# Attention in two halves of the batches over all heads, with the first pair's operands spread over the second half

**Profile.** One profiled execution on the slowest core, in us unless ns is written; L12 is line 12 of the kernel. 1 busy time (PEld: TensorE's weight loads), 2 busy tenths in 40 slices (PEclk: granted clock), 3 DMA queues, 4 the chain that ended last, 5 costly groups with the idle time before them and its releaser, 6 DMA issues.

```text
span 1986.5 us, 31780 instructions
## 1 busy us (share of the span) xinstructions
PE 1952.4 (98%) x11251; PEld 1795.5 (90%) x11251; DVE 1242.0 (63%) x1893; ACT 854.4 (43%) x1545; POOL 629.5 (32%) x829
## 2 busy tenths in 40 slices
PE   6899999999999999999999999999999999999999
PEld 6899999999889889998889988999888998899988
DVE  6887787887876456554455555655446655465553
ACT  5755555555344334443344433444334443344431
POOL 6521212112333333333333333333333333333330
PEclk9999999999999999999999999999999999999999
DMA  9622222233422112221522211222152221122211
GB/s 211 134 62 69 59 67 62 65 128 128 159 82 73 58 63 74 74 69 59 197 83 72 70 61 63 74 73 70 58 195 86 71 70 61 63 74 73 69 58 42
DMA packets 118204, 167.80 MB, mean 84 GB/s; under 512 B 33392, under 2 KB 66672, under 8 KB 118128
## 3 DMA queue, kind: packets, MB, share of 16 engines
q1 hardware_dynamic: 98288, 113.42, 19.0%
q0 software_dynamic: 18240, 52.97, 8.3%
q10 hardware_dynamic: 1600, 0.39, 0.1%
HBM read 151.01 MB, written 15.73 MB: 84 GB/s over the span
## 4 chain that ended last, share of the span: by engine, by line
PE 77%; DVE 8%; ACT 4%; DMA 3%; issue 3%; POOL 3%; SPq 1%; ACTq 0%; DVEq 0%; POOLq 0%
PE ps L1579 12%; PE ps L1581 12%; PE ps L1580 12%; PE ps L1706 12%; PE ps L1707 12%; PE ps L1705 12%; DMA up_raw<-in_moe_w 2%; PE ps L1652 2%; PE ps L1653 2%; PE ps L1654 2%; DVE up_lo L1082 1%; DVE up_lo L1087 1%; ACT up_hi L729 1%; POOL up_raw L613 1%; DMA up_raw<-in_moe_w_in 1%
## 5 line engine op out<-in xcount | busy, mean ns | idle before, releaser
L1579 PE MATMUL ps<-set_b,up_hi 128*128 128x384 f32 x1456 | 489.4, 336 | 5.5 <-ACT kept L763 2.2
L1581 PE MATMUL ps<-set_b,up_lo 128*128 128x384 f32 x1456 | 487.1, 335 | 0.0
L1580 PE MATMUL ps<-set_b,up_hi 128*128 128x384 f32 x1456 | 486.9, 334 | 0.0
L588 POOL DMA_DIRECT2D up_raw<-in_moe_w x276 | 200.3, 730 | 450.5 <-DVE up_lo L1087 418.6
L1579 PEld LDWEIGHTS ps<-set_b,up_hi 128*128 128x128 f32 x1456 | 273.4, 188 | 11.8 <-ACT kept L763 3.3
L1580 PEld LDWEIGHTS ps<-set_b,up_hi 128*128 128x128 f32 x1456 | 273.4, 188 | 2.9
L1581 PEld LDWEIGHTS ps<-set_b,up_lo 128*128 128x128 f32 x1456 | 273.3, 188 | 0.0
L1302 DVE SCALAR_TENSOR_TENSOR acc<-ps,P,acc 128x512 f32<-128x512 f32 x126 | 94.6, 750 | 281.9 <-PE ps L1707 281.9
L725 ACT ACTIVATE up_hi<-up_raw 128x768 fp32r<-128x768 f32 x120 | 101.2, 843 | 365.6 <-DMA up_raw<-in_moe_w 313.0
L607 POOL TENSOR_TENSOR up_raw<-up_raw 128x256 f32<-128x256 f32 x120 | 90.2, 752 | 429.4 <-DVE up_lo L1082 429.2
L1705 PE MATMUL ps<-dn,h 128*128 128x512 f32 x576 | 224.4, 390 | 1.4 <-DVE dn L1092 1.4
(11 more groups left out here) (134 smaller groups left out, 3413.3 us busy)
## 6 DMA issues: line engine op xcount, KB each, us to landing
dn_raw<-in_moe_w SPq DMA_DIRECT2D x192, 256.0 KB, 2.6
up_raw<-in_moe_w POOLq DMA_DIRECT2D x92, 256.0 KB, 3.1
up_raw<-in_moe_w POOLq DMA_DIRECT2D x184, 128.0 KB, 2.8
dn_raw<-in_moe_w_out SPq DMA_DIRECT2D x48, 256.0 KB, 2.7
xs<-ring SPq DMA_DIRECT2D x28, 384.0 KB, 2.9
set_b<-xs SPq DMA_DIRECT2D x12, 768.0 KB, 5.6
up_raw<-in_moe_w_in SPq DMA_DIRECT2D x24, 256.0 KB, 2.7
up_raw<-in_moe_w_in SPq DMA_DIRECT2D x48, 128.0 KB, 2.7
```

The lines of the kernel that those rows point to most:

```text
L588: pool.dma_start(up_raw[:, at * 256:at * 256 + width].rearrange("p (k f) -> p k f", f=128), w1_v[ds(e, 1), :, kt, f * 128:(f + 1) * 128].r ...
L1579: nc.tensor.matmul(dst, ah, bh, start=first and kt == 0, stop=False, skip_group_check=True)
L1580: nc.tensor.matmul(dst, ah, bl, start=False, stop=False, skip_group_check=True)
L1581: last = nc.tensor.matmul(dst, al, bh, start=False, stop=kt == 1, skip_group_check=True)
```

**Starting point.**

| what | value |
|---|---|
| time, median of 3 runs | 1989.9 us (1989.68 to 1991.76) |
| the profiled execution's own time | 1988.14 us |
| its span in the profile | 1986.5 us |
| TensorE busy (matmul) | 1952.4 us, 98% |
| VectorE busy | 1242.0 us, 63% |
| ScalarE busy | 854.4 us, 43% |
| GpSimd busy | 629.5 us, 32% |
| granted TensorE clock | 1.0 |

**Reference program.**

```python
# q, k, v: (4, 8, 576, 64), float32
q_c, k_c, v_c = (t.reshape(B, H, S // 64, 64, D) for t in (q, k, v))
scores = q_c @ k_c.transpose(0, 1, 2, 4, 3) / sqrt(D)
attn = softmax(scores, axis=-1)                      # max subtracted, 1e-9 added to the sum
x = (attn @ v_c).reshape(B, H, S, D).transpose(0, 2, 1, 3).reshape(B * S, H * D)   # (2304, 512)

h = x @ w_in                                         # (512, 2048)
x = (h - tanh(h)) @ w_out                            # (2048, 512)

P = exp(x @ w_gate - max)                            # (2304, 8)
for _ in range(8):
    P /= P.sum(1, keepdims=True) + 1e-9
    P /= P.sum(0, keepdims=True) + 1e-9
    P *= N / E
out = sum(P[:, e:e+1] * (maximum(x @ w1[e], 0) @ w2[e]) for e in range(8))
```

**Modification.** The order of the steps becomes batches 0 and 1 for all four head pairs, then batches 2 and 3 for all four, so pair 0's tokens are complete after eight steps. The tails are loaded for two batches at a time into one buffer for each head pair (four buffers instead of two), with a semaphore for each head pair and half; they need not wait for a buffer any longer, and these loads stand in 14 consecutive steps instead of six. The order of pair 0's pieces, and the steps in which ScalarE and VectorE make them, are new: all are made within the loop, by step 17. The second weight load (`UP_LOADS`) moves from step 15 to 12, and the mixing and splitting of the first two sets of weights (`MIX_AT`, `up_plain_*`, `up_mixed_*`) moves by one or two steps; `up_plain_hi(1, 1)` moves into step 17.

```diff
--- before.py
+++ after.py
@@ -25,8 +25,8 @@
     HP = H // 2
     STEPS = HP * B
 
-    STEP = [(j, b) for j in range(HP // 2) for b in range(B)]
-    STEP += [(j, b) for part in (range(0, 2), range(2, B)) for j in range(HP // 2, HP) for b in part]
+    BATCHES = (range(0, 2), range(2, B))
+    STEP = [(j, b) for part in BATCHES for j in range(HP) for b in part]
     KD = D // 128
     KF = F // 128
     TOK = 384
@@ -141,7 +141,7 @@
         q_in = [carve(FULL).rearrange("p (c h) -> p c h", h=128) for _ in range(3)]
         k_in = [carve(FULL).rearrange("p (c h) -> p c h", h=128) for _ in range(3)]
 
-        tail_in = [carve(B * 128).rearrange("p (b x) -> p b x", b=B) for _ in range(2)]
+        tail_in = [carve(B * 128).rearrange("p (b x) -> p b x", b=B) for _ in range(HP)]
 
         turned_sb = [carve(3 * S).rearrange("p (x s) -> p x s", x=3) for _ in range(2)]
         prob = [carve(NPAIR * 128) for _ in range(2)]
@@ -249,7 +249,7 @@
         gate_loaded = sem("gate_loaded")
         q_loaded = [sem("q_loaded0"), sem("q_loaded1")]
         k_loaded = [sem(f"k_loaded{x}") for x in range(3)]
-        tail_loaded = [sem("tail_loaded0"), sem("tail_loaded1")]
+        tail_loaded = [[sem(f"tail_loaded{part}{j}") for j in range(HP)] for part in range(2)]
         q_paired = sem("q_paired")
         v_loaded = [sem(f"v_loaded{x}") for x in range(3)]
         turned = sem("turned")
@@ -376,8 +376,8 @@
             return ap.rearrange("p (k c) -> p k c", k=2)
 
 
-        X0_ORDER = [(B11, 0), (T1, 0), (B11, 1), (T1, 1), (B21, 0), (B22, 0), (T2, 0), (B21, 1), (T3, 0), (T4, 0),
-                    (B22, 1), (T2, 1), (T3, 1), (T4, 1)]
+        X0_ORDER = [(B11, 0), (B11, 1), (T1, 0), (B21, 0), (T1, 1), (B22, 0), (T2, 0), (B21, 1), (B22, 1), (T3, 0),
+                    (T2, 1), (T4, 0), (T3, 1), (T4, 1)]
         X0_ADDS = [(o, kt) for o, kt in X0_ORDER if o in (T1, T2, T3, T4)]
 
         def x0_src(o, kt):
@@ -392,11 +392,12 @@
 
 
 
-        UP_LOADS = (4, 15)
-        MIX_AT = {6: ((0, 0),), 7: ((0, 1),), 9: ((0, 2),), 10: ((0, 3),), 16: ((1, 0),), 17: ((1, 1),)}
-        TAILS_AT = {1: (1, 0), 2: (1, 1), 5: (2, 0), 6: (2, 1), 8: (3, 0), 9: (3, 1)}
-        HI_AT = {5: ((B11, 0),), 7: ((T1, 0),), 9: ((B11, 1),), 11: ((T1, 1),), 13: ((B21, 0),), 14: ((B22, 0),),
-                 15: ((T2, 0), (B21, 1)), 16: ((T3, 0), (T4, 0), (B22, 1)), 17: ((T2, 1), (T3, 1))}
+        UP_LOADS = (4, 12)
+        MIX_AT = {6: ((0, 0),), 7: ((0, 1),), 8: ((0, 2),), 9: ((0, 3),), 14: ((1, 0),), 15: ((1, 1),)}
+        TAILS_AT = {i: (i // 8 + (i % 8) // 6, (i // 2 + 1) % 4, i % 2) for i in range(14)}
+        HI_AT = {5: ((B11, 0),), 7: ((B11, 1),), 8: ((T1, 0),), 9: ((B21, 0),), 10: ((T1, 1),), 11: ((B22, 0),),
+                 12: ((T2, 0), (B21, 1)), 13: ((B22, 1), (T3, 0)), 14: ((T2, 1),), 15: ((T4, 0),), 16: ((T3, 1),),
+                 17: ((T4, 1),)}
 
 
         SET_AT = {0: (X1, 0), 1: (X1, 1), 4: (X2, 0), 5: (X2, 1), 7: (Y0, 0), 8: (Y0, 1),
@@ -437,12 +438,12 @@
                                  k[b, 2 * j + h, 0:FULL, :].rearrange("(c p) d -> p c d", p=128)
                                  ).then_inc(k_loaded[i % 3], 16)
 
-            def load_tails(j, x, src):
-                wait(sp, turned, B * (j - 1))
+            def load_tails(part, j, x, src):
+                bs = slice(BATCHES[part].start, BATCHES[part].stop)
                 for h in range(2):
-                    sp.dma_start(tail_in[j % 2][x * CH:(x + 1) * CH, :, h * HD:(h + 1) * HD],
-                                 src[:, 2 * j + h, FULL:S, :].rearrange("b p d -> p b d")
-                                 ).then_inc(tail_loaded[j % 2], 16)
+                    sp.dma_start(tail_in[j][x * CH:(x + 1) * CH, bs, h * HD:(h + 1) * HD],
+                                 src[bs, 2 * j + h, FULL:S, :].rearrange("b p d -> p b d")
+                                 ).then_inc(tail_loaded[part][j], 16)
 
             def load_up(u, n, of, quads):
 
@@ -489,15 +490,15 @@
                                      ).then_inc(row_loaded[row], 16)
 
             load_q(0)
-            load_tails(0, 0, q)
+            load_tails(0, 0, 0, q)
             for i in range(STEPS):
                 if i:
                     load_k(i)
                 if i + 1 < STEPS:
                     load_q(i + 1)
                 if i in TAILS_AT:
-                    j, x = TAILS_AT[i]
-                    load_tails(j, x, (q, k)[x])
+                    part, j, x = TAILS_AT[i]
+                    load_tails(part, j, x, (q, k)[x])
                 if i in UP_LOADS:
                     load_up1(0, UP_LOADS.index(i))
             sp.dma_start(wg[:, :, :], w_gate.rearrange("(k p) e -> p k e", p=128)).then_inc(gate_loaded, 16)
@@ -903,25 +904,25 @@
                 act.dma_start(k_in[0][:, :, h * HD:(h + 1) * HD],
                               k[0, h, 0:FULL, :].rearrange("(c p) d -> p c d", p=128)).then_inc(k_loaded[0], 16)
             for h in range(2):
-                act.dma_start(tail_in[0][CH:2 * CH, :, h * HD:(h + 1) * HD],
-                              k[:, h, FULL:S, :].rearrange("b p d -> p b d")).then_inc(tail_loaded[0], 16)
+                act.dma_start(tail_in[0][CH:2 * CH, 0:2, h * HD:(h + 1) * HD],
+                              k[0:2, h, FULL:S, :].rearrange("b p d -> p b d")).then_inc(tail_loaded[0][0], 16)
             for s in range(STEPS + 2):
                 if s >= 5:
                     store_x(s - 5)
                 x0_his(HI_AT.get(s, ()))
-                if s == 8:
+                if s == 6:
                     up_plain_hi(0, 0)
-                elif s == 12:
+                elif s == 10:
                     up_mixed_hi(0, 0)
+                elif s == 17:
+                    up_plain_hi(1, 1)
                 if s >= 2:
                     exp_scores(s - 2)
                 copy_turned(s)
 
 
-            up_plain_hi(1, 1)
             keep_p1(0, 0)
             store_x(STEPS - 3)
-            x0_his([(T4, 1)])
             keep_p5(0)
             copy_turned(STEPS + 2)
             up_mixed_hi(1, 1)
@@ -1350,42 +1351,48 @@
             for s in range(2, STEPS + 2):
                 shift(s - 2)
 
-                if s in (5, 9):
-                    x0_low(B11, s // 9)
-                elif s in (6, 10):
-                    x0_t1(s // 10)
-                elif s in (7, 11):
-                    x0_low(T1, s // 11)
+                if s == 5:
+                    x0_low(B11, 0)
+                elif s == 6:
+                    up_plain_lo(0, 0)
+                elif s == 7:
+                    x0_t1(0)
+                    x0_low(B11, 1)
                 elif s == 8:
-                    up_plain_lo(0, 0)
+                    x0_low(T1, 0)
+                elif s == 9:
+                    x0_t1(1)
+                    x0_low(B21, 0)
+                elif s == 10:
+                    x0_low(T1, 1)
+                    up_mixed_lo(0, 0)
+                elif s == 11:
+                    x0_t2(0)
+                    x0_low(B22, 0)
                 elif s == 12:
-                    up_mixed_lo(0, 0)
+                    x0_low(T2, 0)
+                    x0_t3(0)
+                    x0_low(B21, 1)
                 elif s == 13:
-                    x0_low(B21, 0)
+                    x0_t2(1)
+                    x0_low(B22, 1)
+                    x0_low(T3, 0)
                 elif s == 14:
-                    x0_low(B22, 0)
-                    x0_t2(0)
+                    x0_t4(0)
+                    x0_low(T2, 1)
                 elif s == 15:
-                    x0_t3(0)
-                    x0_t4(0)
-                    x0_low(T2, 0)
+                    x0_t3(1)
+                    x0_low(T4, 0)
                 elif s == 16:
-                    x0_low(B21, 1)
-                    x0_t2(1)
-                    x0_t3(1)
+                    x0_t4(1)
+                    x0_low(T3, 1)
                 elif s == 17:
-                    x0_low(T3, 0)
+                    x0_low(T4, 1)
                 normalise(s - 2)
 
 
-            x0_low(T4, 0)
-            x0_low(B22, 1)
             up_plain_lo(1, 1)
-            x0_t4(1)
-            x0_low(T2, 1)
-            x0_low(T3, 1)
             make11(0)
-            x0_low(T4, 1)
             up_mixed_lo(1, 1)
             gate11(0, 0)
             rest11(0, 0)
@@ -1529,13 +1536,13 @@
                     pe.wait_ge(q_paired, s + 1)
                     pe.wait_ge(k_loaded[s % 3], 32 * (s // 3 + 1))
                     j, b = STEP[s]
-                    pe.wait_ge(tail_loaded[j % 2], 64 * (j // 2 + 1))
+                    pe.wait_ge(tail_loaded[b // 2][j], 64)
                     for c in range(RUN):
                         nc.tensor.transpose(T_ps[:, 0, :].rearrange("p (t c) -> p c t", c=RUN)[:, c, :],
                                             q_in[s % 3][:, c, :], ident)
                     for c in range(RUN):
```

(2 more changed lines are left out.)

**Estimate beforehand.** No engine alone was taken to bound attention, with VectorE the limit late and TensorE holding the kernel afterwards. Terms -1.2 - 1.8 + 1.0 - 0.5 = -2.5 us gave 1987.4 us, range 1984.3 to 1991.3.

**After the run.** Change in run time: +0.17%.

The changed kernel took 1994.05 us (median of 17 runs, 1990.0 to 1997.66) against 1990.06 us for the kernel before (17 runs beside them). The ratio is 1.0017, 95% interval 1.001 to 1.0025: slower by 3.4 us (2.0 to 5.0), a small change that is clear of the noise.

A forecast was written before the change was run, and what follows sets the result against it.

The forecast's parts named there:

- The tails were booked as a gain of 0.5 us: In the crowded DMA stretch, tails moving in smaller transfers, some later, were to bring relief of perhaps 0.5 us.
- the strongest way to the other side: SyncE issuing: half of eight added tail steps delayed 1.2 us each, giving 1992.2 us; chance of slower 0.10.
- 1.2 us won in the crowded late step: Late attention step with three pair 0 subtractions: 5.20 us between row maxima should become 4.0, gaining 1.2 us.
- 1.0 us charged for the crowd in the middle: Steps 12 and 13, now three subtractions each, with VectorE just 3.4 us free in 40 to 60 us: 1.0 us lost.
- 1.8 us won behind the loop: Behind the loop, most of TensorE's waits for VectorE's low parts and ScalarE's store should go, gaining 1.8 us.

**Why the prediction was wrong.**

The forecast was 1987.4 us, 2.5 us faster; the kernel took 1994.05 us, 3.4 us slower by the ratio (1.0017), outside the range of 1984.3 to 1991.3.

**The main cause: the second weight load was moved in front of keys that the next step needs, in an issue queue that the tail loads had filled.** With that load put back from step 12 to 15 (and its mixing and splitting with it) the kernel took 1989.46 us, ratio to the kernel before 0.9992 (0.9982 to 1.0002), where the change has 1.0017 (1.001 to 1.0025). It is the only single reversal whose interval is clear of that of the change. The chain of waits of the changed kernel shows the path: three issues of the weight load from 56.07 to 57.74 us, then the keys of step 13, landing 5.15 us after their issue, and TensorE idle for 2.76 us. With the load put back that wait was 0.98 us, while the time from the start of the keys' issue to TensorE's start on them was no shorter (6.55 us, 6.33 in the changed kernel), so it was the place in the queue that counted, not the bytes of the load. And with the load left in step 12, but the queue relieved of the tail issues from step 6 on, the steps around it lost nothing (16.77 us from step 11 to 15 instead of 17.85).

The same move put the split of these weights (0.84 us) on ScalarE ahead of the last exponential, which began 2.0 us after its input was ready; without it the stretch from the last row maximum to the unbroken products fell from 12.13 to 10.83 us. The two account for 2.6 us of the profiles. The times differ by 4.6 us in the medians and by 5.0 us in the ratios, which, estimated from their two intervals, may be 2.5 to 7.5 us. A part of the rest can be the clock. Two other kernels with the load in step 12 waited 2.82 and 3.05 us at that place, the granted clock fell to 0.50 (1.2 GHz), and steps 11 to 15 took 19.6 and 19.7 us instead of 17.85. The mean granted clock of all executions points the same way: 0.9983 for the changed kernel and 0.9990 with the load put back, which is about 1.4 us of 1990, an estimate. It is a hint only, since the changed kernel with its tails loaded for four batches at once, whose profile has no such wait, had 0.9984.

On the clock, "TensorE: Matmul & The Clock Gate" of the Trainium skill (Part 1, "What you observe") says that the change to the full clock comes at a point that differs from run to run. In these traces the fall differs as well. Idle waits of 2.76 us and 2.82 us at the same place of two kernels ended with the clock at 1.00 in one and at 0.50 in the other, and in one profile (the changed kernel with its last exponential first) it stayed at 1.00 over an idle wait of 3.43 us and fell to 0.50 in a later one of 3.05 us.

Point by point:

- *The sum held no term for the weight load.* Its move is in the diff and was priced nowhere. That is the first step that failed, and by the times the largest: putting it back gave 4.6 us.
- *The tails were booked as a gain of 0.5 us.* That is the second step that failed, and by the profiles the most mis-sized. The sum took the crowded DMA engines for the limit. But the new order needs a new head pair's tails every two steps instead of every four, so in steps 0 to 4 SyncE issues ten tail loads at about 0.63 us where it issued four. From the row maximum of step 0 to that of step 5 the kernel took 24.66 us instead of 21.05 and 21.37 (two profiles): 3.45 us lost. With the early ones issued by ScalarE, same bytes and sizes, it was 22.74 us, and the time 1993.08 us, ratio 1.0002 (0.9989 to 1.0015), which is clear neither of the kernel before nor of the change. With twice the issues for the same bytes the kernel took 2010.06 us while the transfers themselves landed faster.
- *The queue of SyncE was named as the strongest way to the other side, at 1992.2 us, and given too little weight.* The mechanism was right. The 1.22 us that it took for two issues is the time of one slow issue; that a pair of tail issues takes 1.25 us made the figure fit by luck. The delay was put into half of eight added steps; what was missed is that it bites first where the loads are needed soonest, and that the queue had no pause left for anything else put into it.
- *1.2 us won in the crowded late step.* The step in which VectorE made three subtractions of pair 0 took 5.20 us, and 3.66 us after the change. But the steps before it paid, so steps 11 to 15 took 17.85 us instead of 17.0. Without the weight load in the way that step took 4.42 us and the stretch 16.57 us: 0.4 us won of the 1.2.
- *1.0 us charged for the crowd in the middle.* Wrong in sign: steps 5 to 11 took 25.94 us instead of 27.0, although VectorE was busy for 19.51 of 20 us there. They do not make up for the early loss, since they took 25.94 and 25.97 us also in the two kernels whose early tails ScalarE issued. Why they got faster was not tried.
- *1.8 us won behind the loop.* Both waits of TensorE in front of the products are gone (0.70 us for VectorE's low parts and 1.06 us for ScalarE's store), but the last exponential came 2.0 us late and the stretch grew by 0.3 us, to 12.13. With the exponential put first it was 10.88 us: about 1 us of the gain was there, and was given back by the order of ScalarE's work in one step.

From the profiles the change sums to -0.65 (start), +3.45 (steps 0 to 5), -1.05 (5 to 11), +0.85 (11 to 15) and +0.3 (hand-over), 2.9 us until the unbroken products, against the mean of two profiles of the kernel before.

What stays open is how far the tail issues would cost time without the weight load in their way. Put alone on the kernel before, they gave 1.0008 (0.9997 to 1.002). With the weight load back in step 15 and the early loss of 3.4 us still in the profile, the kernel was level with the one before; having ScalarE issue the early tails and putting the last exponential first as well gave 1988.65 us, 0.8 us less, a difference that these intervals cannot tell from none or from the 2.7 us by which the products began earlier. And the changed kernel with its tails loaded for four batches at once, in six steps, still took 1994.97 us (1.0017), though its profile has no long wait in step 13, so that wait is not the only way to such a time; it loses 4.6 us in steps 0 to 5, where it has as many issues as the change and more bytes.

The page "DMA: Bandwidth & Descriptors" of the Trainium skill, section "Issuing engines are not separate DMA queues", says that starting DMAs from several engines saves only the time of issuing, which it calls usually small beside the transfer. Here that time decided: with about 0.5 to 0.6 us an issue and six issues in a step of about 4 us (nine in the step of the weight load), issuing filled the step, and moving twelve of them to another engine gave 1.9 us back in the first five steps.

**What to carry to other kernels.**

Count the issues of each DMA queue per step and multiply by the time that the trace shows for one, before asking how busy the DMA engines are; a queue that issues without pauses can be the limit, and splitting a load in two doubles its cost there even if the bytes and their timing improve. In such a queue every load delays all behind it, so put a load that has time behind those that the next step needs, and price each line of a diff that moves one. When work is taken out of a crowded step of an in-order engine, look at what now stands ahead of the operation on the critical path, since a gain is easily given back there.

**What the hardware showed.**

- A typical issue on SyncE took about 0.6 us for a tail load, the same for 64, 32 and 16 KB (0.62, 0.61, 0.60), 0.43 to 0.6 us for 128 KB of queries or keys, and 0.3 us for one row of 256 bytes. I had taken it to be independent of the shape. About one issue in ten took 0.8 to 1.9 us, in the kernel before as well (9 of 85 up to 70 us); what makes them slow is open.
- With 512 KB of weights issued just ahead of the keys of step 13, TensorE started on them 6.33 us after their issue began, without it 6.55 us after: what the load ahead cost them was its time in the issue queue.
- A wait of TensorE of 2.82 or 3.05 us went with 6 to 8 us in which slices of 2 us had a granted clock mostly at 0.50, and the same 36 matmuls took 1.91 instead of 1.27 us; waits of 2.76 and 3.43 us did not. A late load is then paid for again: steps 11 to 15 took 19.6 and 19.7 us instead of 17.85.
